# Dispatch stage of an attention and expert kernel: one first layer and its neighbours in another order

### What is the reference?

```python
N, D, E, F = (1536, 512, 8, 1024)
logits = x @ w_gate + modality_bias[modality_id]
e_idx = np.argmax(logits, axis=1)
...
gate_w = probs[np.arange(N), e_idx]
for e in range(E):
    mask = e_idx == e
    h = np.maximum(x[mask] @ w1[e], 0.0)
    out[mask] = gate_w[mask, None] * (h @ w2[e])
```

### What does the change do?

TensorE: the two slices of `second_layer` come before the table is read; the fourth and fifth turns no longer stand ahead of the first layer, and the turns from 3 on are interleaved with it. ScalarE: the copy `xTf` comes after the third gating instead of the fourth. VectorE: two parts of `w2_low` and three copies come before the table is read; the other two parts come after the fifth and the seventh copy.

```diff
 # ScalarE
-            for n in range(4):
+            for n in range(3):
                 gated(n)
             act.wait_ge(xT_ready, 2)
             nc.scalar.activation(xTf[:, :, :], xT[:, :, bass.ds(nc.scalar.snap(of_first[1], min_val=0, max_val=P), P)],
                                  ACT.Copy).then_inc(xTf_ready, 1)
-            for n in range(4, 7):
+            for n in range(3, 7):
                 gated(n)
 # VectorE
+            w2_low(0, (0, 1))
+            for n in range(3):
+                take_xT(n)
             dve.wait_ge(table_ready, 1)
             tiles_of = experts(dve)
...
-            for n in range(4):
-                w2_low(0, (n,))
+            for n in range(3, 5):
                 take_xT(n)
-            for n in range(4, TILES):
+            w2_low(0, (2,))
+            for n in range(5, 7):
+                take_xT(n)
+            w2_low(0, (3,))
+            for n in range(7, TILES):
                 take_xT(n)
             dve.sem_inc(x2_ready, 1)
 # TensorE
+            second_layer(range(2, 4))
             pe.wait_ge(table_ready, 1)
             tiles_of = experts(pe)
             of_first = next(tiles_of)
             pe.sem_inc(tA_done, 1)
             pe.sem_inc(tB_done, 1)
-            second_layer(range(2, 4))
-            for n in range(FC - 4):
+            for n in range(3):
                 turn_x(n)
                 second_layer((n + 4,))
-            turn_x(FC - 4)
+            second_layer((FC - 1,))
             pe.wait_ge(w1_in[0], 16)
             pe.wait_ge(xTf_ready, 1)
             for f in range(FC):
                 first_layer((f,), w1s[0], xTf)
-                if f + 5 < TILES:
-                    turn_x(f + 5)
+                turn_x(f + 3)
+            turn_x(FC + 3)
             turn_y(0)
```

### What does the profiler show before the change?

One profiled execution on the slowest core, in us unless ns is written; L12 is line 12 of the kernel. 1 busy time (PEld: TensorE's weight loads), 2 busy tenths in 40 slices (PEclk: granted clock), 3 DMA queues, 4 the chain that ended last, 5 costly groups with the idle time before them and its releaser, 6 DMA issues. The chain is left out here.

```text
span 746.8 us, 13137 instructions
## 1 busy us (share of the span) xinstructions
PE 720.7 (97%) x4017; PEld 608.5 (81%) x4017; DVE 570.9 (76%) x944; ACT 499.9 (67%) x916; POOL 320.1 (43%) x289
## 2 busy tenths in 40 slices
PE   5999999999999989999999999999999999999996
PEld 4889888989998768888888878778887888878884
DVE  6989999999999665629993181498888787887874
ACT  6878788888887653549993272566666656666562
POOL 7767566778741460000000000055454754557543
PEclk9999999999999999999999999999999999999999
DMA  3811111104133368418992000132322423225221
GB/s 128 289 48 39 57 37 47 59 18 160 40 119 128 104 183 285 166 66 313 353 366 84 0 29 0 29 109 88 92 104 85 153 100 100 99 86 169 84 81 60
DMA packets 40532, 85.05 MB, mean 114 GB/s; under 512 B 5585, under 2 KB 9841, under 8 KB 40497
## 3 DMA queue, kind: packets, MB, share of 16 engines
q1 hardware_dynamic: 37776, 77.01, 30.3%
q0 software_dynamic: 2000, 6.98, 2.9%
q10 hardware_dynamic: 720, 0.64, 0.2%
HBM read 76.82 MB, written 6.68 MB: 112 GB/s over the span
## 5 line engine op out<-in xcount | busy, mean ns | idle before, releaser
L601 POOL TENSOR_TENSOR hres<-hexp,hres 128x512 f32<-128x512 f32 x46 | 59.6, 1297 | 305.7 <-DVE hres L1268 305.7
L668 ACT ACTIVATE pTh<-psA 128x384 fp32r<-128x384 f32 x192 | 83.9, 491 | 39.3 <-PE psA L1376 39.0
L949 DVE TENSOR_TENSOR pTl<-psA,pTh 128x384 fp32r<-128x384 f32 x192 | 97.7, 551 | 9.3 <-ACT pTh L668 8.3
L1370 PE MATMUL psA<-K,Q 128*128 128x384 f32 x384 | 92.9, 365 | 3.7 <-ACT K L705 1.7
L942 DVE TENSOR_SCALAR_CACHE_REDUCE psA<-psA 128x768 f32<-128x768 f32 x96 | 91.9, 957 | 3.7 <-PE psA L1370 3.7
L659 ACT ACTIVATE probs<-psA,negmax 128x768 f32<-128x768 f32 x96 | 87.3, 910 | 2.9 <-DVE psA L942 2.5
L1222 DVE TENSOR_TENSOR wil<-rawi,wih 128x512 fp32r<-128x512 f32 x48 | 79.2, 1651 | 6.6 <-ACT wih L787 6.6
L859 ACT ACTIVATE habs<-psA 128x512 f32<-128x512 f32 x48 | 28.7, 598 | 76.8 <-PE psA L1632 74.8
L1206 DVE SCALAR_TENSOR_TENSOR hTl<-psA,hTh 128x512 fp32r<-128x512 f32 x32 | 21.5, 689 | 73.6 <-ACT hTh L767 73.3
L1376 PEld LDWEIGHTS psA<-ident_r,probs_bits 128*128 128x128 f32 x576 | 59.6, 144 | 17.1 <-issue 7.5
L604 POOL TENSOR_TENSOR hsum<-hsum,hres 128x512 f32<-128x512 f32 x46 | 69.7, 1514 | 8.2 <-POOL hres L601 8.2
(11 more groups left out here) (243 smaller groups left out, 1661.1 us busy)
## 6 DMA issues: line engine op xcount, KB each, us to landing
w2s<-in_moe_w SPq DMA_DIRECT2D x9, 2048.0 KB, 10.1
w1s<-in_moe_w SPq DMA_DIRECT2D x9, 2048.0 KB, 10.3
rawi<-in_moe_w_in SPq DMA_DIRECT2D x48, 256.0 KB, 2.6
rawo<-in_moe_w_out SPq DMA_DIRECT2D x48, 256.0 KB, 2.7
raw<-in_qk SPq DMA_DIRECT2D x16, 384.0 KB, 3.2
vs<-in_v SPq DMA_DIRECT2D x16, 192.0 KB, 2.4
x_rows<-X SPq DMA_DIRECT2D x1, 1728.0 KB, 6.8
x_rows<-X SPq DMA_DIRECT2D x1, 1512.0 KB, 5.5
```

What stands on the lines that cost most here:

```text
L668: nc.scalar.activation(pTh[u // TPGR % 2][:, g * TPH:(g + 1) * TPH, u % TPGR * P:(u % TPGR + 1) * P], psA[2][:, g, 0:HALF].rearrange("p (t ...
L949: V.tensor_tensor(pTl[u // TPGR % 2][:, g * TPH:(g + 1) * TPH, cols], psA[2][:, g, 0:HALF].rearrange("p (t n) -> p t n", t=TPH), pTh[u // ...
L1370: last = T.matmul(psA[u % 2][:, h, 0:HALF], qs[par][:, cols], ks[par][:, h * HALF:(h + 1) * HALF], start=start, stop=not start)
```

### How fast was the old version?

| what | value |
|---|---|
| time, median of 3 runs | 746.81 us (746.05 to 746.9) |
| the profiled execution's own time | 748.6 us |
| its span in the profile | 746.8 us |
| TensorE matmul busy | 720.7 us (97%) |
| VectorE busy | 570.9 us (76%) |
| ScalarE busy | 499.9 us (67%) |
| GpSimd busy | 320.1 us (43%) |
| mean granted TensorE clock | 0.996 |

### What happened to the run time?

The edit hardly moved the run time (-0.26%).

The changed kernel takes 744.62 us (median of 7 runs, 743.96 to 746.82) against 746.9 us (7 runs, 746.05 to 747.35). The ratio is 0.9974, with a 95% interval of 0.9962 to 0.9985: 1.9 us less, between 1.1 and 2.8. In the profile the span goes from 746.8 to 742.6 us, more than the timed runs show; the reason turns out to be something in the profiled execution of the kernel before.

A forecast was written before the change was run, and what follows sets the result against it. The path was taken to run through TensorE, fed by ScalarE's gating and VectorE's copies. A prompt copy (1.4 us gained, 745.4) and a late release (746.7), weighed about evenly, gave 0.9 us gained: 745.9 us, range 744.7 to 747.3.

The forecast's parts named there:

- The two cases behind the forecast: Start of the first layer: second copy prompt, 745.4 us, or late release stays, nothing gained, 746.7; weighed about evenly.
- the late release at 269.0 and the half clock: Before the first layer: second copy and fourth gating idle 1.72 and 2.98 us until 269.0; next 2 us at clock 0.55.
- if the copy comes promptly, the last gather bounds the stage: End of the stage: gather issued at 275.33, landing 3.8, gating 0.72, turning 0.54; last copy near 280.6 instead of 282.02.
- nothing waits long for VectorE's register reads behind the third copy: On VectorE: its register reads move behind the third copy, where nothing waits long for them; no size given.
- TensorE then has nothing to do between the last turn and the end of the last copy: End of the stage: TensorE idles there, where before the last slice of the first layer stood; 0.7 us in the slower case.
- The way to end slower: TensorE waits for first tile and last copy (0.7 us), low clock reaches further into first layer (0.9 us): 748.4.
- the better case: Second copy prompt: first layer some 3 us earlier, but the last gather bounds the stage; 1.4 us gained, 745.4.

### Why the range held and the reasons were only half right

The forecast was 745.9 us, within 744.7 to 747.3, with "within 0.2%" the likeliest outcome. Measured are 744.62 us and a ratio of 0.9974; on the 746.81 us known then that is 744.9. It is a gain of about twice the 0.9 us forecast, near the low end of the range, and 0.2% was passed by the point value, not by the whole interval.

The two cases behind the forecast, 745.4 and 746.7 us, give 746.05 when weighed evenly, a gain of 0.75 and not 0.9; and the terms of the first add up to 280.4, not 280.6 (275.33 + 3.8 + 0.72 + 0.54 = 280.39), a gain of 1.6 instead of 1.4 us. That the range held is partly luck: both cases start from a stall that other executions of the same kernel do not have, and 744.9 is only 0.2 us inside the low end.

**The main cause.** VectorE's four weight splits (`w2_low`) stood between its first copies and held up what TensorE needed. They did two things. They spaced the copies at 1.74 us, so that the first layer, which stood behind five turns, could start only 11.2 us after the first gather was issued. And each of them held up an indirect DMA that GpSimd was issuing, so that the last of 12 gathers was issued at 15.47 us; with two of the splits ahead of the copies and two behind the last issue it was 14.06. VectorE's part of the change alone gave a ratio of 0.9981, and 0.9972 together with TensorE's earlier slices: all that the whole change gives (0.9974). Placing only the splits elsewhere gave 0.9984, while the first layer started no earlier (11.3 us). What was won there are two waits of TensorE inside the first layer: 0.5 us for a copy, and 1.05 us for the tenth gather, which was issued 1.4 us later than it need be and also landed late, 4.9 us after its issue against 3.7 to 4.2 in five other versions. Why it landed late is open, so the share of the held-up issues is argued and not shown.

The new order of turns alone gave 0.9982, with copies and issues as they were: the first layer no longer waits for the fourth and fifth turns (it starts at 9.9 instead of 11.2 us). On top of the rest of the change it adds nothing that could be measured (0.9974 with it, 0.9972 without). With both, little waiting is left in front of TensorE's own work: in the kernel after 10.9 us lie between the start of the first layer and the turning of `yrow`, the result of the tile computed early, and in a version in which no gather is waited for on TensorE 10.7.

**Step: the late release at 269.0 and the half clock are what the kernel before loses.** This failed. In the profile before, the second copy started 10.11 us after the first gather's issue, TensorE idled 1.70 us until 269.82, and 2 us with a granted clock of 0.55 followed, mostly the lower level of 1.2 GHz. The kernel before, run again with only a register operation added, took the same time (1.0004) and had the second copy at 8.30 us and a clock of 1.00 throughout the stage; so did three more kernels with VectorE's old order. The stall belonged to one execution: that one took 748.6 us, 1.7 more than the median, and its stage 29.8 us instead of 28.3. What happened in it stays open: the profile names a remote releaser and no run of the series repeated it. The Trainium skill (TensorE: Matmul & The Clock Gate, Part 1) describes a gate that lets through a share of the clock by how busy the engine has been; by it, the low clock would be a result of the idle time before, and the order of the two in this trace agrees: the clock is 1.00 while TensorE idles from 268.1 to 269.8, 0.78 from 269.8 to 270.5, then 0.50 until 273.5.

**Step: if the copy comes promptly, the last gather bounds the stage, 1.4 us gained.** The chain holds in the profile of the changed kernel: the last gather is issued at 273.14, gated at 276.97 (3.83 us later) and its copy starts near 278.4, 5.25 us behind the issue where the sum had 5.06. The term that was mis-sized is the issue time of the last gather, 275.33, which the sum took as given. That is 16.45 us after the first gather, lengthened by the stall, in which two issues took 2.00 and 1.84 us beside splits; without the stall it was 15.47. And the change itself moves it, because it moves the splits: to 15.0 us in two profiles, and to 14.5 with VectorE's part alone. In the changed kernel the last gather binds little: with two splits moved behind the last issue it came at 14.06 us and `yrow` was turned at 20.05, against 21.09 and 20.40 in two profiles of the changed kernel, but the time stayed the same (0.9973).

**Step: nothing waits long for VectorE's register reads behind the third copy.** It held. With VectorE's read moved behind the third copy, and splits and copies still alternating, the kernel took 1.0008 of the time before, and with TensorE's two slices of the second layer ahead of its read 0.9999. Neither place gains anything that could be measured.

**Step: TensorE then has nothing to do between the last turn and the end of the last copy.** It held, and was small: 0.22 us are marked on the matmul, and putting the last slice behind the last turn took that wait away and gained nothing (0.9977); in that version the last turns take 0.94 us instead of 0.7, held it seems by the last gating.

**The way to end slower** (waiting for the first tile, the low clock in the first layer, 748.4 us) didn't come about: the first tile was ready at 266.2 us, 0.9 us before TensorE loaded the first weights of the first layer (267.13), and the clock stayed at 1.00.

The gain of 1.9 us lies above the 1.4 us of the better case. In profiles without that stall the stage went from 28.3 to between 26.3 and 27.0 us.

### What carries over to other kernels?

A stall with a remote releaser in one profile should be seen in a second profile of the same kernel before a sum is built on it; here it was 1.8 us for the copy and 1.5 us for the stage. Where GpSimd issues indirect DMAs one after another, look at the duration of each issue beside VectorE's instructions: a `tensor_tensor` with both inputs in SBUF belongs before the first or behind the last of them, or beside an issue that has started already. Then ask whether the last issue ends anything: moving it another 0.9 us earlier gained nothing here that could be measured. When two changes relieve waits in front of one floor, their gains alone (1.4 and 1.3 us) need not add up; both together gave 1.9 us, and each could be left out of the whole without a measurable loss. And one profile of each kernel doesn't settle tenths: two profiles of the changed kernel differ by 0.7 us in this stage.

### What did the runs show of the hardware?

An indirect DMA's issue on GpSimd (0.95 us alone) that starts while VectorE runs a 1.22 us `tensor_tensor` with both inputs in SBUF ends 0.80 to 0.83 us after that instruction's end, up to 2.00 us in all (kernel before: issue at 269.63 beside the split of 269.59). Two issues that started 0.01 us behind the `tensor_tensor` were not lengthened (0.95), and the `tensor_tensor` took 1.26 and 1.27 us. One that had started 0.18 us before it was not lengthened, nor was the split beside it (1.22 us). VectorE's copies from PSUM of 0.69 us left issues at 0.95 us. The Trainium skill (SBUF — State Buffer, Who interferes with whom) says that VectorE and GpSimd share a pair of SBUF interfaces, that the one that starts first holds it for the whole instruction, and that a two-input `tensor_tensor` contends only with a GpSimd operation that reads SBUF.
A gather of the same shape took between 3.5 and 5.6 us from the start of its issue to the gating that waited for it; most took 3.5 to 4.2. The late ones are not explained.
